# VectorE in place of TensorE for turning a block's X rows, and router logits in four column groups

## The diff under test

In the expert stage the four TensorE transposes of a block are replaced by one VectorE transpose of 32 x 32 squares over 128 x 512. So that squares suffice, `x_rows` and the gate matrices are stored with the model columns in another order, and each block is loaded by four DMAs of 32 partitions, in pieces of 512 B, instead of one. VectorE does the turn of block b+2 after h_low(b).

In the router, the gate matrices (padded to 32 columns) become the stationary operand; four products go to four column groups of TensorE, ScalarE copies the result to SBUF (`gate_t`), and one more product adds the four parts.

```diff
@@ ScalarE
-                act.dma_start(xb[:, :], x_routed[bass.ds(row, P), :]).then_inc(sm["x_loaded"], 16)
+                for c in range(NQ):
+                    part = x_routed[bass.ds(row, P), c * P:(c + 1) * P]
+                    act.dma_start(xb[c * Q:(c + 1) * Q, :].rearrange("j (q n) -> j q n", q=NQ),
+                                  part.rearrange("(q j) n -> j q n", j=Q)).then_inc(sm["x_loaded"], 16)
...
+                    if route and PART_AT <= t <= PART_AT + 2 * (NT - 1) and (t - PART_AT) % 2 == 0:
+                        act.wait_ge(sm["part_done"], CREDIT + (b - 1) * NT + (t - PART_AT) // 2 + 1)
+                        copy(gate_t[:, (t - PART_AT) // 2, :], ps[:, O_BANK, 2 * P:3 * P], "gate_ev")
@@ VectorE
+            def x_turn(b):
+                dve.wait_ge(sm["x_loaded"], CREDIT + 16 * NQ * (b + 1))
+                nc.vector.transpose(ps[:, 0, :].rearrange("p (k q j) -> p q k j", k=KC, q=NQ),
+                                    xb[:, :].rearrange("p (q k i) -> p q k i", q=NQ, k=KC)).then_inc(sm["xt_done"], 1)
...
                 h_turn(b, par, [1, 2, 3])
                 h_low(b)
+                dve.wait_ge(sm["xlo_done"], CREDIT + b + 2)
+                x_turn(b + 2)
@@ TensorE
-            def gate(g, r, j):
+            def gate_parts(place, r, j):
                 pe.wait_ge(sm["xt_ev"], CREDIT + 2 * (r * NT + j + 1))
                 for k in range(KC):
-                    mm = pe.matmul(g, xr_t[:, j % 2, k, :], wg[:, k, :], start=(k == 0), stop=(k == KC - 1))
-                return mm.then_inc(sm["gate_done"], 1)
+                    mm = pe.matmul(place[k * GP:(k + 1) * GP, :], wg[:, k, :], xr_t[:, j % 2, k, :], start=True, stop=True)
+                mm.then_inc(sm["part_done"], 1)
+
+            def gate(g, r, j):
+                pe.wait_ge(sm["gate_ev"], CREDIT + r * NT + j + 1)
+                return pe.matmul(g, gate_t[:, j, :], gate_sum[:, :], start=True, stop=True).then_inc(sm["gate_done"], 1)
...
-            def x_transpose(b):
-                pe.wait_ge(sm["x_loaded"], CREDIT + 16 * (b + 1))
-                for k in range(KC):
-                    tr = pe.transpose(ps[:, 0, k * P:(k + 1) * P], xb[:, k * P:(k + 1) * P], ident[:, :])
-                tr.then_inc(sm["xt_done"], 1)
...
                     first(b, par, True)
-                    x_transpose(b + 1)
                     second(b - 1)
```

More of the change, by code:

```diff
@@ L86, in build_program @@
         ones = sb("ones", [P, P], BF16)
-        wg = sb("wg", [P, KC, 2 * NE], F32)
+        GP = P // KC
+        wg = sb("wg", [P, KC, GP], F32)
         noise_sb = sb("noise_sb", [P, NB, NT, NE], F32)
@@ L125, in build_program @@
         fold = sb("fold", [P, DH], F32, a)
+        gate_t = sb("gate_t", [P, NT, P], F32, a)
+        gate_sum = sb("gate_sum", [P, 2 * NE], F32, a)
         e_sb = sb("e_sb", [P, 2, S], F32, a)
@@ L230, in build_program @@
         X_AT = 7
-        GATE_AT = X_AT + 4
+        PART_AT = X_AT + 2
+        GATE_AT = PART_AT + 4
         G_DONE = GATE_AT + 2 * (NT - 1)
@@ L237, in build_program @@
             raw_loaded split_done qk_done max_done inverted stat_done exp_done mask_done pt_done ev_done pv_done o_done
-            xt_tp xt_ev gate_done g_copied z_neg z_exp z_ln gap_ready gap_exp taken_done rank_done rank_read
+            xt_tp xt_ev part_done gate_ev gate_done g_copied z_neg z_exp z_ln gap_ready gap_exp taken_done rank_done rank_read
             idx_ready scattered pad_ready padded tab_done
@@ L265, in part @@
             return slice(half * (FC // 2), (half + 1) * (FC // 2))
+        Q = 32
+        NQ = P // Q
         CREDIT = 1
@@ L306, in _ @@
             sp.wait_ge(sm["idx_made"], CREDIT + 1)
-            sp.wait_ge(sm["x_loaded"], CREDIT + 16)
+            sp.wait_ge(sm["x_loaded"], CREDIT + 16 * NQ)
             for b in range(NB):
@@ L505, in exp @@
                         if i % 2 == 0 and i >= 4:
-                            act.wait_ge(sm["gate_done"], CREDIT + (b - 1) * NT + i // 2 - 1)
+                            act.wait_ge(sm["part_done"], CREDIT + (b - 1) * NT + i // 2 - 1)
                         copy(xr_t[:, (i // 2) % 2, 2 * (i % 2):2 * (i % 2) + 2, :], beside(t)[:, :, 0:P], "xt_ev")
@@ L549, in _ @@
                 if j >= 2:
-                    act.wait_ge(sm["gate_done"], CREDIT + (NB - 1) * NT + j - 1)
+                    act.wait_ge(sm["part_done"], CREDIT + (NB - 1) * NT + j - 1)
                 nc.scalar.activation(xr_t[:, j % 2, :, :], ps[:, j % 2, :].rearrange("p (k r) -> p k r", k=KC),
                                      ACT.Copy).then_inc(sm["xt_ev"], 2)
+                for i in [j - 1, j] if j == NT - 1 else [j - 1] if j else []:
+                    act.wait_ge(sm["part_done"], CREDIT + (NB - 1) * NT + i + 1)
+                    copy(gate_t[:, i, :], ps[:, 4 + i % 2, 0:P], "gate_ev")
             router_logs(NB - 1)
@@ L671, in _ @@
             nc.vector.tensor_tensor(fold[:, :], ident[:, 0:DH], ident[:, DH:P], ALU.add).then_inc(sm["zero_x"], 1)
+            link(nc.vector.tensor_copy(gate_sum[:, :], ident[:, 0:2 * NE]))
+            for k in range(1, KC):
+                add = nc.vector.tensor_tensor(gate_sum[:, :], gate_sum[:, :], ident[:, k * GP:k * GP + 2 * NE], ALU.add)
+                if k < KC - 1:
+                    link(add)
+            add.then_inc(sm["zero_x"], 1)
             STEPS, RANK_STEP = 13, 10
@@ L780, in normalize @@
                     lo, hi, r = tiles[0], tiles[-1] + 1, rows_of(tiles[-1])
+                    quarters = x_rows[(b if h >= 0 else b - 1) % 2][0:r, lo:hi, :].rearrange("p j (c k i) -> p j c k i", c=NQ, k=KC)
+                    c = (h * DH // Q) % NQ
                     nc.vector.tensor_tensor(
-                        x_rows[(b if h >= 0 else b - 1) % 2][0:r, lo:hi, (h % H) * DH:(h % H + 1) * DH], sums[0:r, 0:hi - lo, :],
-                        row_rcp[0:r, h % 2, lo:hi].unsqueeze(2).to_broadcast([r, hi - lo, DH]),
+                        quarters[:, :, c:c + DH // Q, (h % H) * DH // P, :],
+                        sums[0:r, 0:hi - lo, :].rearrange("p j (c i) -> p j c i", i=Q),
+                        row_rcp[0:r, h % 2, lo:hi].unsqueeze(2).unsqueeze(3).to_broadcast([r, hi - lo, DH // Q, Q]),
                         ALU.mult).then_inc(sm["o_done"], 1)
@@ L898, in hidden @@
                 h_low(b)
+                dve.wait_ge(sm["xlo_done"], CREDIT + b + 2)
+                x_turn(b + 2)
+            x_turn(0)
             x_low(0)
+            dve.wait_ge(sm["xlo_done"], CREDIT + 1)
+            x_turn(1)
             hidden(0, 0)
@@ L972, in _ @@
             pe.wait_ge(sm["consts"], CREDIT + 11 + NE)
-            pe.wait_ge(sm["zero_x"], CREDIT + 11)
+            pe.wait_ge(sm["zero_x"], CREDIT + 12)
             pe.wait_ge(sm["ld_const"], CREDIT + 32)
@@ L1065, in batch @@
                         times_v(t - 2)
+                    if route and PART_AT <= t <= PART_AT + 2 * (NT - 1) and (t - PART_AT) % 2 == 0:
+                        gate_parts(ps[:, O_BANK, 2 * P:3 * P], b - 1, (t - PART_AT) // 2)
                     transpose(t)
@@ L1092, in _ @@
                     tr.then_inc(sm["xt_tp"], 1)
+                if j > 2:
+                    gate(ps[:, 2, (j - 3) * 2 * NE:(j - 2) * 2 * NE], NB - 1, j - 3)
                 if j > 0:
-                    gate(ps[:, 2, (j - 1) * 2 * NE:j * 2 * NE], NB - 1, j - 1)
+                    gate_parts(ps[:, 4 + (j - 1) % 2, 0:P], NB - 1, j - 1)
+            for j in range(NT - 2, NT):
+                gate(ps[:, 2, j * 2 * NE:(j + 1) * 2 * NE], NB - 1, j)
             ranks(ps[:, 3, 0:(NT + 1) * NE], NB - 1).then_inc(sm["rank_done"], 1)
-            def x_transpose(b):
-                pe.wait_ge(sm["x_loaded"], CREDIT + 16 * (b + 1))
-                for k in range(KC):
-                    tr = pe.transpose(ps[:, 0, k * P:(k + 1) * P], xb[:, k * P:(k + 1) * P], ident[:, :])
-                tr.then_inc(sm["xt_done"], 1)
             def first(b, par, reuse):
@@ L1132, in _ @@
             pe.wait_ge(sm["idx_ready"], CREDIT + NB)
-            x_transpose(0)
             first(0, 0, False)
-            x_transpose(1)
             with pe.Fori(0, BLOCKS // 2) as b2:
@@ L1228 @@
     noise = np.ascontiguousarray(tiled(np.asarray(moe_noise).reshape(B, S, E), E).transpose(2, 0, 1, 3))
-    gate = np.concatenate([moe_w_gate, moe_w_noise], axis=1).reshape(KC, P, 2 * E)
-    gate = np.ascontiguousarray(gate.transpose(1, 0, 2))
+    gate = np.concatenate([moe_w_gate, moe_w_noise], axis=1).reshape(KC, P // 32, 32, 2 * E)
+    gate = gate.transpose(1, 0, 2, 3).reshape(KC, P, 2 * E)
+    gate = np.ascontiguousarray(np.concatenate([gate.transpose(1, 0, 2), np.zeros((P, KC, P // KC - 2 * E), np.float32)], axis=2))
     def first_chunks(w):
```

## The computation

```python
# 1. attention, 4 batches x 8 heads, 576 x 64 each
scores = scale * q @ k.T
thresh = max(scores, -1) - tau
attn = softmax(where(scores >= thresh, scores, -1e9))
x = (attn @ v).reshape(2304, 512)
# 2. mixture of 8 experts, two per token
noisy = x @ w_gate + log1p(exp(x @ w_noise)) * noise
w = softmax(top2(noisy))
x = sum over the two: w[k] * (relu(x @ w1[e]) @ w2[e])       # 512 -> 1024 -> 512
# 3. dense layer, 512 -> 2048 -> 512
out = elu(x @ w_in) @ w_out
```

## Baseline

| | |
|---|---|
| time, median of 3 runs | 1417.6 us (1416.62 to 1420.59) |
| profiled execution: time, span | 1421.21 us, 1419.6 us |
| PE, weight loads, DVE, ACT, POOL: busy share of the span | 93%, 79%, 65%, 35%, 30% |
| chain that ended last, by engine | PE 87%, DVE 4%, DMA 3% |
| turns of X on TensorE (L1101), first and last start | 459.8 us, 958.1 us |
| granted TensorE clock from 480 to 960 us | 1.00 in each stretch of 40 us |

### One profiled run, no edit

The page is one execution under the profiler, slowest core; times in us unless marked ns, Lnnn a source line. Parts: engine busy times, 40 slices in busy tenths (PEclk is TensorE's granted clock), DMA queues, the critical chain, the costliest instruction groups (busy, mean ns, idle before and its releaser), DMA issues.

```text
span 1419.6 us, 25240 instructions
## 1 busy us (share of the span) xinstructions
PE 1324.9 (93%) x7952; PEld 1124.3 (79%) x7953; DVE 917.1 (65%) x2159; ACT 491.2 (35%) x940; POOL 419.4 (30%) x368
## 2 busy tenths in 40 slices
PE   6999999989982899999999999994989999999999
PEld 5888778778761788888888888883889999989897
DVE  5877787777864688888887787773443434343432
ACT  4666666656651111122112211111122222223222
POOL 5443363363332404152441523502611010101000
PEclk9999999999995899999999999997999999999999
DMA  6544365355323427455475554713512020102000
GB/s 175 150 133 118 113 184 162 94 173 157 99 95 134 158 73 238 164 204 184 141 247 191 175 192 146 255 57 101 175 43 66 0 66 0 66 0 66 0 23 23
DMA packets 67531, 171.89 MB, mean 121 GB/s; under 512 B 9232, under 2 KB 13456, under 8 KB 67472
## 3 DMA queue, kind: packets, MB, share of 16 engines
q0 software_dynamic: 25792, 79.70, 17.6%
q1 hardware_dynamic: 27856, 66.23, 14.4%
q10 hardware_dynamic: 13824, 25.17, 5.2%
HBM read 143.51 MB, written 27.53 MB: 120 GB/s over the span
## 4 chain that ended last, share of the span: by engine, by line
PE 87%; DVE 4%; DMA 3%; POOL 2%; issue 2%; ACT 1%; ACTq 1%; POOLq 0%; DVEq 0%; SPq 0%
PE ps L1038 6%; PE ps L1115 6%; PE ps L1117 6%; PE ps L1116 6%; PE ps L1126 6%; PE ps L1128 6%; PE ps L1053 6%; PE ps L1127 6%; PE ps L1184 4%; PE ps L1166 4%; PE ps L1182 4%; PE ps L1167 4%; PE ps L1183 4%; PE ps L1168 4%; PE ps L1029 3%; PE ps L1030 3%
## 5 line engine op out<-in xcount | busy, mean ns | idle before, releaser
L879 DVE STREAM_TRANSPOSE ps<-ps 32x256 f32<-32x256 f32 x688 | 320.3, 466 | 74.4 <-PE ps L1117 64.8
L371 POOL TENSOR_TENSOR w_lo<-w_raw,w_hi 128x1024 fp32r<-128x1024 f32 x80 | 192.2, 2409 | 178.3 <-DMA w_hi<-chunks 115.8
L741 DVE TENSOR_REDUCE row_max<-ps 128x1 f32<-128x576 f32 x160 | 120.6, 754 | 86.0 <-PE ps L1030 83.5
L1126 PE MATMUL ps<-w_hi,ht_hi 128*128 x344 | 140.9, 410 | 4.4 <-DVE ht_lo L888 4.4
L1115 PE MATMUL ps<-w_hi,xb_hi 128*128 x344 | 138.5, 403 | 4.0 <-DVE xb_lo L872 4.0
L510 ACT ACTIVATE e_sb<-ps,stat,exp_scale 128x576 f32<-128x576 f32 x160 | 133.9, 837 | 21.4 <-DVE stat L752 21.2
L1117 PE MATMUL ps<-w_hi,xb_lo 128*128 x344 | 138.0, 401 | 0.0
L1128 PE MATMUL ps<-w_hi,ht_lo 128*128 x344 | 137.2, 399 | 0.0
L1116 PE MATMUL ps<-w_lo,xb_hi 128*128 x344 | 136.7, 397 | 0.0
L1127 PE MATMUL ps<-w_lo,ht_hi 128*128 x344 | 136.3, 396 | 0.0
L1166 PE MATMUL ps<-xt_hi,w_hi 128*128 (+1 forms) x384 | 133.4, 347 | 1.7 <-DVE xt_lo L928 1.7
(11 more groups left out here) (175 smaller groups left out, 2449.4 us busy)
## 6 DMA issues: line engine op xcount, KB each, us to landing
w_raw<-chunks SPq DMA_DIRECT2D x80, 512.0 KB, 3.3
w_hi<-chunks POOLq DMA_DIRECT2D x16, 2048.0 KB, 12.2
xb<-x_routed ACTq DMA_DIRECT2D x45, 256.0 KB, 2.7
y_routed<-y_sb ACTq DMA_DIRECT2D x43, 256.0 KB, 2.4
k_raw<-k SPq DMA_DIRECT2D x32, 288.0 KB, 3.1
q_pair<-q POOLq DMA_DIRECT2D x32, 288.0 KB, 3.6
k_hi<-k POOLq DMA_DIRECT2D x32, 288.0 KB, 4.6
w_hi<-chunks POOLq DMA_DIRECT2D x16, 512.0 KB, 6.5
```

What stands on the lines that cost most here:

```text
L371: nc.gpsimd.tensor_tensor(w_lo[:, col], w_raw[:, s, :], w_hi[:, col].bitcast(F32), ALU.subtract).then_inc(sm["chunk_lo"], 1)
L879: tr = nc.vector.transpose(ht[32 * c:32 * c + 32, :, rows], h_banks(par)[rows].rearrange("p n (k c i) -> p (n k) c i", c=4, i=32)[:, :, c, :])
L1126: pe.matmul(ps[:, Y_BANK, :], ht_hi[:, k, :], w_hi[:, at], start=(k == 0), stop=False)
```

## A guess before measuring

TensorE was taken to bound the expert stage, with VectorE about as full after the change. 1417.6 - 18 (blocks) - 2 (router) + 1 (first loads) gave about 1398.5 us, range 1389 to 1409.

## Measured

The edit saved 1.2% of the run time.

The changed kernel takes 1401.8 us (median of 4 runs, 1398.8 to 1406.35) where the kernel before took 1418.55 us (4 runs, 1416.62 to 1420.59): ratio 0.9883, 95% interval 0.9858 to 0.9908, so 16.75 us or 1.2% less, a little behind the forecast of 1398.5 us and inside its range of 1389 to 1409 us.

A forecast was written before the change was run, and what follows sets the result against it.

The forecast's parts named there:

- TensorE's floor and the pace: Expert stage: without transposes TensorE's floor is 11.16 us per block, VectorE 11.0 to 11.25 us; pace near 11.2, 18 us gained.
- VectorE's turn: Expert stage: the new turn over 512 columns takes 0.67 us at x_low's rate, at most 0.94 us at existing turns' rate.
- The rival that would have made the kernel slower: Expert stage: turn from SBUF at half rate, 1.9 us; VectorE needs 12.2 us per block, about 1440 us; chance of slower 0.08.
- The step that failed: Expert stage: the four loads have some 8 us until the turn needs them, so cost only at the first block.
- The first block: Start of the expert stage: the four loads cost perhaps 1 us, there only.
- The router: Router, 20 times: gate in alternating column groups plus sum even to slightly better on TensorE, ScalarE has room; about -2 us.

## Looking back

### Why the prediction was right

The main cause of the gain is the one forecast: four transposes per block moved off TensorE, the engine that never idled in the expert stage. With the turn alone, and the old router kept, the expert stage fell from 476.73 to 465.99 us, 10.7 of the 16.75 us, and the kernel to a ratio of 0.9918. The router added about 5 us. That the total came within 3.3 us of the forecast is in part luck: the expert stage brought some 7 us less than was put down for it, the router some 3 us more, and the profiled execution after had more of the full clock than the one before (mean 0.972 against 0.968).

**TensorE's floor and the pace: right.** The forecast was that a block's 48 products, 0.23 us apart, would bound it at 11.16 us, with VectorE just as full, so about 11.2 us in place of 11.63 us. Their starts lie 0.2333 us apart, so the floor is 11.20 us. Blocks in which nothing is late take 11.20 us, and with two buffers for X all do; there TensorE never waits from 530 to 930 us, so it is TensorE that sets the pace.

**VectorE's turn: right.** It was bounded by 0.67 us (a subtraction over the same 512 columns) and 0.94 us (twice a turn of 256 columns); it takes 0.73 us. If reading from SBUF costs what reading from PSUM does, the step from 0.47 us for 256 columns to 0.73 us for 512 makes an estimate of about 1.0 ns per column, and the rest is fixed. The rival that would have made the kernel slower, a turn of 1.9 us, did not come. The Trainium skill, page "Vector Engine (DVE) Microarchitecture Reference", section "The reshape front-end and per-opcode configuration", says that the array which transposes squares of 32 x 32 is pipelined to one element per cycle per lane. The trace agrees in so far as 256 further columns take 0.26 us; how many cycles that is, no run here shows.

**The step that failed: that the four loads have some 8 us until the turn needs them, and so cost only at the first block.** They had 9.4 us in one block that was late, more than was put down, but needed 11.7 us from the first issue while an expert's two 2 MB weight loads were in flight. The price of loading beside the weights was left at nothing. VectorE waited for X in six blocks, 11.3 us in all, and TensorE in turn waited for VectorE. The expert stage brought 11.2 us where 18 us were forecast. With a second buffer for X, so that loads are issued a block earlier, the stage took 459.03 us in place of 465.57 us and the kernel 1396.22 us: 6.5 us was the price of the late loads. The median landing of the single load in the kernel before was 2.7 us and the longest 7.2 us; even the longest would have fitted into 8 us, so the old load's rows alone did not show the trouble. The Trainium skill, page "DMA: Bandwidth & Descriptors", section "Queues, rings and completion order", says that each DMA engine takes turns between the queues that have work for it. The trace agrees with such sharing: beside the weights, which are on another queue, loads of X took up to 10.3 us to land, against a median of 2.5 us. Four loads in place of one, with the old turn on TensorE, already gave landings of 8.9 us (2 KB pieces) and 9.2 us (512 B pieces) and a stage longer by 3.9 and 4.9 us; issuing four takes 1.5 us longer than issuing one, and what else in four loads does it is open.

**The first block: right.** Forecast +1 us for the four loads. From their issue to the first turn it is 3.41 us after the change and 3.37 us with the turn alone, in place of 2.66 us with one load: 0.7 us more.

**The router: right in sign, too small.** Forecast -2 us over 20 gates, from the lengths of groups of matmuls: 0.96 us for the old gate against 0.66 us for eight passes in two column groups and 0.24 us for the sum (20 times 0.06 us is in fact 1.2 us). Lengths of overlapping matmuls overstate what they hold. By distances of starts the old gate holds TensorE for 0.81 to 0.89 us, the new parts 0.36 us and their sum 0.14 us, so 0.31 to 0.39 us are saved. At three heads, one in each batch with a router beside it, 1.44 to 1.52 us is gone, in every trace with the new router and in none without; with the heads behind them about 5.1 us, as 15 gates of that saving would give. ScalarE's extra copy cost nothing that is seen there. The router alone gave a ratio of 0.9922, about 11 us; its runs had a mean clock of 0.973 against 0.969, an estimated 5 us of that, and whether the new router raises the clock or chance did is open. The two parts alone, about 11 us each, sum to more than the change's 16.75 us, which their intervals allow; both stand against other runs of the kernel before (median 1421.42 us) than the whole change does (1418.55 us).

The remaining 2.9 us of attention and 2.07 us behind the expert stage, where nothing was changed, go with the clock of the two executions. Counted from the granted clock of each 4 us, attention ran for about 17 us at the lower level before and about 10 us after, and the part behind the expert stage for about 34 and 27 us; at half speed 7 us less are worth an estimated 3.5 us in each, enough for both.

### What to carry to other kernels

Work moved from a full engine to one with idle time is worth its time on the full engine, as long as the sum on the other stays below the new pace; compute both per iteration, by distances of starts. Then look at what feeds the moved work: take the longest landing of its loads, not the median, with the loads split as the change splits them and with the time to issue them all, and check it against the time between issue and need while the largest transfers run. Here one load landed after 7.2 us at most, while four needed 11.7 us from the first issue to the last landing, against 9.4 us at hand. Where that margin is thin, issue the loads earlier: a second buffer brought 6.5 us here.

### What the runs showed of the hardware

One load split into four on the same queue landed later behind large transfers even with pieces of the same size: 8.9 us at most in place of 7.2 us, though the median fell from 2.7 to 1.9 us. Both figures are of one trace each.

TensorE's granted clock fell to the lower of its two levels (1.2 and 2.4 GHz) in the middle of attention, after a stretch in which TensorE was idle for most of 4 us. The table by stretches of the kernel before (busy time and count of PE, PEld, DVE, ACT, POOL; granted clock; DMA share; GB/s) shows it:

```profile
256.00:260.00 4.00, 4.00 (x39) 3.19 (x37) 3.02 (x11) 2.69 (x7) 0.64 (x2) 1.00 0.58 165
260.00:264.00 4.00, 1.52 (x13) 1.17 (x13) 2.44 (x5) 3.96 (x7) 2.38 (x2) 0.92 0.00 0
264.00:268.00 4.00, 4.00 (x22) 3.67 (x23) 2.79 (x10) 2.11 (x5) 0.00 (x0) 0.50 0.01 2
```

TensorE was busy for 1.52 of 4 us, then ran the next 4 us at 0.50. In the seven traces such spells of attention lie at 160 to 192, 260 to 300 and 364 to 400 us, but not all of them in each trace and not at the same length. Runs of one kernel go with the mean clock in the main (14 runs, 1415.83 to 1429.86 us before): the slowest, 1429.86 us, has a mean clock of 0.965, the fastest 0.972.
